# Start addresses of the SBUF tiles that TensorE reads: multiples of 512 and 2048 bytes in an attention, experts and gated-MLP kernel

## What was changed

Every tile gets an alignment for its start address in its partition, 32 bytes as the default. Tiles that TensorE reads in the attention get 512 bytes; the `stage`, `w_hi` and `w_lo` tiles of the MLP, the first tile of the experts (`w1_raw`), the first of the MLP (`y_in`) and `k_raw` get 2048. The big tiles that follow these first ones are whole multiples of 2048 bytes long, so they lie at such multiples too. Within the attention the declarations are put in another order. No instruction is added or removed, and none works on other data.

```diff
-        def sb(name, shape, dt=F32, scope=ctx):
-            return scope.enter_context(nc.sbuf_tensor(name, shape, dt))
+        LINE = 512
+        PAGE = 2048
+
+        def sb(name, shape, dt=F32, scope=ctx, align=32):
+            return scope.enter_context(nc.sbuf_tensor(name, shape, dt, align_bytes=align))
...
-        ident = sb("ident", [P, P])
-        ones = sb("ones", [P, P], BF16)
-        before = sb("before", [P, P], BF16)
+        ident = sb("ident", [P, P], align=LINE)
+        ones = sb("ones", [P, P], BF16, align=LINE)
+        before = sb("before", [P, P], BF16, align=LINE)
...
-        wgo = sb("wgo", [P, KD, 2 * E])
+        wgo = sb("wgo", [P, KD, 2 * E], align=LINE)
...
-        stage = [[sb(f"stage_{w}{i}", [P, 512]) for w in "gvo"] for i in range(2)]
-        w_hi = [[sb(f"w_hi_{w}{i}", [P, 512], F32R) for w in "gvo"] for i in range(2)]
-        w_lo = [[sb(f"w_lo_{w}{i}", [P, 512], F32R) for w in "gvo"] for i in range(2)]
+        stage = [[sb(f"stage_{w}{i}", [P, 512], align=PAGE) for w in "gvo"] for i in range(2)]
+        w_hi = [[sb(f"w_hi_{w}{i}", [P, 512], F32R, align=PAGE) for w in "gvo"] for i in range(2)]
+        w_lo = [[sb(f"w_lo_{w}{i}", [P, 512], F32R, align=PAGE) for w in "gvo"] for i in range(2)]
...
-        k_raw = sb("k_raw", [P, TB // 2, H, 2, D], F32, att)
+        k_raw = sb("k_raw", [P, TB // 2, H, 2, D], F32, att, PAGE)
         k_in = sb("k_in", [P, TB // 2, 2, H, D], F32, att)
+        v_first = sb("v_first", [P, NT, HP, D], F32, att, LINE)
+        v_mid = sb("v_mid", [P, NT, HP, 2 * D], F32, att, LINE)
+        v_last = sb("v_last", [KO, NT, HP, D], F32, att, LINE)
+        q_in = [sb(f"q_in{i}", [P, DM], F32, att, LINE) for i in range(2)]
+        q_t = [sb(f"q_t{i}", [P, H, P], F32, att, LINE) for i in range(2)]
+        probs_p = [sb(f"probs{i}", [P, 2 * HK], F32, att, LINE) for i in range(4)]
+        probs = [t[:, :].rearrange("p (h j) -> p h j", h=2)[:, :, 0:NKEY] for t in probs_p]
+        p_t = [sb(f"p_t{i}", [P, 3, P], F32, att, LINE) for i in range(2)]
+        x_tile = [sb(f"x_tile{i}", [P, DM], F32, att, LINE) for i in range(2)]
+        x_t = sb("x_t", [P, KD, P], F32, att, LINE)
+        k_all = sb("k_all", [P, HP, NT, NKEY], F32, att, LINE)
...
-        w1_raw = sb("w1_raw", [P, KD, F], F32, moe)
+        w1_raw = sb("w1_raw", [P, KD, F], F32, moe, PAGE)
...
-        y_in = sb("y_in", [P, NT, DM], F32, mlp)
+        y_in = sb("y_in", [P, NT, DM], F32, mlp, PAGE)
```

More of the change, by code:

```diff
@@ L125, in attention_moe_gated_mlp @@
         att = ExitStack()
-        k_raw = sb("k_raw", [P, TB // 2, H, 2, D], F32, att)
+        k_raw = sb("k_raw", [P, TB // 2, H, 2, D], F32, att, PAGE)
         k_in = sb("k_in", [P, TB // 2, 2, H, D], F32, att)
-        k_sum = [sb(f"k_sum{i}", [P, NSUM], F32, att) for i in range(2)]
[L129 to L140, removed]
+        v_first = sb("v_first", [P, NT, HP, D], F32, att, LINE)
[9 more added lines that the diff above has]
+        k_all = sb("k_all", [P, HP, NT, NKEY], F32, att, LINE)
+        mean_w = [sb(f"mean_w{i}", [P, 2 * NSUM + 4], F32, att, LINE) for i in range(3)]
+        mean_end = sb("mean_end", [32, NSUM], F32, att, LINE)
+        bias = sb("bias", [P, 3, NKEY], F32, att, LINE)
+        k_sum = [sb(f"k_sum{i}", [P, NSUM], F32, att) for i in range(2)]
         neg_max = [sb(f"neg_max{i}", [P, 2], F32, att) for i in range(4)]
-        p_t = [sb(f"p_t{i}", [P, 3, P], F32, att) for i in range(2)]
         row_sum = [sb(f"row_sum{i}", [P, H], F32, att) for i in range(2)]
@@ L145, in attention_moe_gated_mlp @@
         row_inv = [sb(f"row_inv{i}", [P, H], F32, att) for i in range(2)]
-        x_tile = [sb(f"x_tile{i}", [P, DM], F32, att) for i in range(2)]
-        x_t = sb("x_t", [P, KD, P], F32, att)
         att.close()
         moe = ExitStack()
-        w1_raw = sb("w1_raw", [P, KD, F], F32, moe)
+        w1_raw = sb("w1_raw", [P, KD, F], F32, moe, PAGE)
         w2_raw = sb("w2_raw", [P, KF, DM], F32, moe)
```

## The program it belongs to

```python
# attention: B=2, H=8, S=768, D=64, block=32, window=16
k_sum = k.reshape(B, H, nb, block, D).max(axis=3)
v_sum = v.reshape(B, H, nb, block, D).mean(axis=3)
scores_l = where(|i - j| < window, scale * q @ k.T, -1e9)
scores_s = scale * q @ k_sum.T + log(block)
a = softmax(concat([scores_l, scores_s]))
x = (a @ concat([v, v_sum])).transpose(0, 2, 1, 3).reshape(1536, 512)
# experts: N=1536, D=512, E=8, F=1024, the best expert alone
e_idx = argmax(x @ w_gate)
out[mask] = gate_w * sigmoid(x @ w_output_gate)[e] * (relu(x[mask] @ w1[e]) @ w2[e])
# gated MLP: d_model=512, d_ff=1536
return (sigmoid(x @ w_gate) * (x @ w_val)) @ w_out
```

## Baseline

| | |
|---|---|
| median of 3 runs | 665.33 us (663.78 to 666.37) |
| profiled execution: time, span | 664.47 us, 662.7 us |
| TensorE matmuls busy | 607.6 us, 92% of the span |
| TensorE weight loads busy | 499.4 us, 75% |
| VectorE busy | 298.0 us, 45% |
| ScalarE busy | 258.8 us, 39% |
| GpSimd busy | 48.8 us, 7% |
| mean granted TensorE clock | 0.968 of full speed |
| HBM traffic | 102 GB/s over the span |

### Its profile

How to read it: one execution, slowest core, us unless ns; L and a number is a source line. 1 busy time by engine, 2 the same in 40 slices (tenths; PEclk the granted TensorE clock), 3 DMA queues, 4 the chain that set the end, 5 groups by cost and what they waited for, 6 DMA issues and landing times.

```text
span 662.7 us, 9896 instructions
## 1 busy us (share of the span) xinstructions
PE 607.6 (92%) x3104; PEld 499.4 (75%) x3105; DVE 298.0 (45%) x679; ACT 258.8 (39%) x559; POOL 48.8 (7%) x105
## 2 busy tenths in 40 slices
PE   3889999981879999999949999999999999999997
PEld 3487699971668888888737888888888888888885
DVE  6355366657632732552214434344434343433332
ACT  5376377741523522442204333343334333433321
POOL 4120200000111111111110000000000000000000
PEclk9999999995889999999978999999999999999999
DMA  7764022212761451011036432323433333433301
GB/s 188 168 155 131 22 65 63 63 49 84 252 251 45 151 183 47 32 42 47 32 98 213 126 94 77 94 82 103 141 94 95 95 96 95 159 95 95 96 16 63
DMA packets 90697, 67.87 MB, mean 102 GB/s; under 512 B 32112, under 2 KB 75120, under 8 KB 90672
## 3 DMA queue, kind: packets, MB, share of 16 engines
q1 hardware_dynamic: 86704, 57.32, 29.7%
q0 software_dynamic: 2240, 7.08, 3.1%
q10 hardware_dynamic: 1728, 3.15, 1.3%
HBM read 58.10 MB, written 9.70 MB: 102 GB/s over the span
## 4 chain that ended last, share of the span: by engine, by line
PE 85%; DMA 5%; ACT 4%; DVE 4%; issue 2%; SPq 0%; DVEq 0%; POOLq 0%
PE bank L1076 10%; PE bank L1075 10%; PE bank L1077 10%; PE bank L1088 5%; PE bank L1086 5%; PE bank L1087 5%; PE bank L1025 4%; PE bank L845 4%; PE bank L1027 4%; PE bank L1026 4%; PE bank L1006 3%; PE bank L1004 3%; PE bank L1005 3%; PE bank L853 2%; PE bank L1013 2%; ACT probs L582 2%
## 5 line engine op out<-in xcount | busy, mean ns | idle before, releaser
L1391 DVE TENSOR_TENSOR hid<-bank,sig 128x512 f32<-128x512 f32 x36 | 24.9, 692 | 143.9 <-PE bank L1077 143.9
L1075 PE MATMUL bank<-x_hi,w_hi_g 128*128 128x512 f32 x144 | 58.1, 403 | 0.9 <-DVE x_lo L1384 0.9
L1076 PE MATMUL bank<-x_lo,w_hi_g 128*128 128x512 f32 x144 | 57.7, 401 | 0.0
L1077 PE MATMUL bank<-x_hi,w_lo_g 128*128 128x512 f32 x144 | 57.7, 400 | 0.0
L1076 PE MATMUL bank<-x_lo,w_hi_v 128*128 128x512 f32 x144 | 57.1, 396 | 0.0
L1088 PE MATMUL bank<-w_hi_o,hid_lo 128*128 128x512 f32 x144 | 57.0, 396 | 0.0
L1086 PE MATMUL bank<-w_hi_o,hid_hi 128*128 128x512 f32 x144 | 57.0, 396 | 0.0
L1087 PE MATMUL bank<-w_lo_o,hid_hi 128*128 128x512 f32 x144 | 56.9, 395 | 0.0
L1077 PE MATMUL bank<-x_hi,w_lo_v 128*128 128x512 f32 x144 | 56.8, 394 | 0.0
L1075 PE MATMUL bank<-x_hi,w_hi_v 128*128 128x512 f32 x144 | 56.6, 393 | 0.0
L582 ACT ACTIVATE probs<-probs,neg_max 128x184 f32<-128x184 f32 x96 | 42.2, 439 | 28.4 <-DVE neg_max L1180 28.1
(11 more groups left out here) (192 smaller groups left out, 1184.3 us busy)
## 6 DMA issues: line engine op xcount, KB each, us to landing
stage_g<-in_moe_w_gate_dram SPq DMA_DIRECT2D x36, 256.0 KB, 3.4
stage_v<-in_moe_w_val_dram SPq DMA_DIRECT2D x36, 256.0 KB, 3.8
stage_o<-in_moe_w_out_dram SPq DMA_DIRECT2D x36, 256.0 KB, 2.7
w_raw<-in_moe_w_dram SPq DMA_DIRECT2D x6, 1024.0 KB, 5.0
w_raw<-in_moe_w_dram SPq DMA_DIRECT2D x3, 2048.0 KB, 9.2
q_in<-in_q_dram SPq DMA_DIRECT2D x12, 256.0 KB, 3.3
k_raw<-in_k_dram SPq DMA_DIRECT2D x6, 512.0 KB, 6.0
x_tokens<-x_tile SPq DMA_DIRECT2D x12, 256.0 KB, 2.2
```

The source lines that it names most:

```text
L1075: pe.matmul(bank[w][:, :], w_hi[u][w][:, cols], x2_hi[:, tg, kk, :], start=(kk == 0), stop=False)
L1076: pe.matmul(bank[w][:, :], w_hi[u][w][:, cols], x2_lo[:, tg, kk, :], start=False, stop=False)
L1077: last = pe.matmul(bank[w][:, :], w_lo[u][w][:, cols], x2_hi[:, tg, kk, :], start=False, stop=(kk == KD - 1))
```

## A guess before measuring

TensorE was taken as the bound, so only shorter matmuls could help. Of a possible 26 + 9 = 35 us (630 us), a little over a third, 13 us, gave 652 us, 8 in 10 between 630 and 667.

## On the chip

Change in run time: -1.6%.

The kernel after the change took 654.37 us (median of 4 runs, 652.51 to 654.92), the kernel before 664.56 us beside it. The ratio is 0.984, 95% interval 0.981 to 0.987: 10.2 us less, and between 8.6 and 12.8 us by the interval. The profiled execution of after has a span of 650.7 us, 12.0 us less than that of before.

A forecast was written before the change was run, and what follows sets the result against it.

The forecast's parts named there:

- a guessed share of a larger sum: MLP and experts: a little over a third, 13 us, of a 35 us excess taken as likeliest to go, giving 652 us.
- The step that failed: MLP output product 233 ns a matmul, experts' second product 228 ns; may differ because weight tiles start 352 and 448 bytes past 512.
- The prediction's sum: All excess goes: 1296 MLP matmuls x 20 ns + 624 of the experts x 15 ns = 35 us, time 630 us.
- the sum's lower term: The MLP only comes to the experts' 228 ns: 1296 matmuls x 5 ns = 6.5 us, time 659 us.
- The rival: Tiles at equal places modulo 2048 make reads collide: 5 ns on each of 1920 matmuls, 10 us, 675 us; slower: 0.12.
- The prediction's upper term: All excess goes, 26 us in the MLP and 9 us in the experts (624 matmuls x 15 ns), time 630 us.

## Afterwards

### Why the prediction was right in its size and wrong in its cause

- **Forecast.** It said 652 us with 630 to 667, faster with a chance of 0.58. Measured were 654.37 us, 10.2 us less than the 664.56 us of before. The bound was read rightly: in the MLP TensorE was busy for the whole of a window of 294.7 us, at a granted clock of 1.00, and the same work took 286.3 us afterwards. These 8.4 us are the main part of the 12.0 us by which the two profiled spans differ. That 652 came so close is in part luck: it was a guessed share of a larger sum, and the reason given for it was wrong.

- **The main cause.** The matmuls and weight loads are the same in number and shape; the mean distance from one matmul's start to the next fell from 233.5 to 226.7 ns in that window, and 1248 matmuls x 6.8 ns = 8.5 us. What the runs tie this to is the place of a product's moving tile against its stationary one. In the kernel before, the two lay 416 bytes apart (480 and 64 modulo 512), after the change 0. Putting 416 bytes of unused space into the old kernel, so that both lie at 480 modulo 512 and nothing of the MLP at a multiple of 64, gave the same 226.7 ns, the same 286.3 us, and 657.03 us in all; so a start at a multiple of 512 or 2048 bytes was not needed for it. The other direction holds too: moving the experts' stationary tiles by 32 bytes against their weights in the new kernel raised their first product from 226.5 to 233.5 ns, and moving them by 256 in the second left it at 228.1 (227.6 without). In the MLP's window of both traces the load of a stationary tile starts 3 ns after the matmul ahead of its own and takes 188 ns (medians). Every run moved the stationary tiles of a product together, so whether it is a matmul's own stationary tile that counts or the one loaded while it runs is not told apart.

- **The step that failed: the reason for the two distances.** The prediction saw that the MLP's matmuls were 233 ns apart and the experts' 228, of the same form, and put that down to the place of the MLP's weight tiles by itself. The comparison was the right one and the reading was wrong. The 228 ns were no level of their own: a block of 24 matmuls of the experts comes behind transposes, starts at distances of some 224 to 237 ns, and at a granted clock of 1.00 settles at 226.7 by its eleventh matmul, in the old kernel too (in one such block 231 ns over ten matmuls, then 226.7 over twelve), while the MLP's stream never settled there. With these tiles at a multiple of 64, as the experts' were, and the other operand 128 bytes off, the mean distance in the MLP was still 232.9 ns, and the kernel took 663.99 us, against 665.31 for the old kernel beside it. The experts' tiles are all whole multiples of 512 bytes long and follow one another, so they lie alike wherever the first one starts: moved together by 32 bytes they stayed at 227.5 and 228.1 ns, and with the stationary ones alone moved by 32 the first product took 233.5. The MLP's weights are declared in another place than its other tiles, with small tiles of odd sizes in between.

- **The size of the sum.** The prediction's sum has an excess of 20 ns in each matmul of the MLP and 15 in each of the experts, 35 us together, and it guessed that a little over a third, 13 us, would go. No run shows an excess of that size, or a settled distance of 233 - 20 = 213 ns. What went was 6.8 ns a matmul in the MLP and 0.5 ns in the experts; the settled distance is then 226.7 ns, and no placing tried here went below it. The measured gain is nearer the sum's lower term, the MLP coming down to the experts' distance (6.5 us forecast at 5 ns, 8.4 us measured at 6.8 ns).

- **The rival.** The prediction's case for a slower kernel was that equal places modulo 2048 make the reads of the two operands collide, for 10 us more. The opposite is so: with both at a multiple of 2048 the MLP had its 226.7 ns. No kernel here was slower for it.

- **The experts and the attention.** The prediction's upper term counted 9 us of gain for the experts. Their distances went from 227.0 to 226.5 and from 228.1 to 227.6 ns, some 0.3 us, as a block settled at 226.7 ns some three matmuls earlier; the window of the stage was 1.0 us shorter. Nothing was counted for the attention, and 2.0 us of the span's difference lie ahead of the first scores. Most of that is the scatter of two single executions: over four kernels with the new attention the scores start at 15.2 us in the mean, over three with the old one at 15.9. With k_raw alone at a multiple of 2048 the kernel took 663.84 us against 665.31, ratio 0.998 (0.997 to 0.9995), and the last k load at the start took 6.13 us instead of 7.11. As aligned loads took 5.7 to 6.9 us in five kernels and the others 7.1 to 7.2 in three, a part of under a microsecond is likely, and it is not told from scatter.

Why the place of the one tile against the other costs time no trace shows: the place was varied and the time measured, the mechanism was not seen. What was measured is the time: 226.7 or 233.5 ns by the place of the one tile against the other in the MLP, and 226.5 or 233.5 in the first product of the experts.

### What to carry to other kernels

Where matmuls with fresh weights follow one another without a gap, measure the distance of their starts and compare it between stages of the same form: a few ns that differ steadily (6.8 of 233.5 here, with the same work of VectorE and ScalarE) can point to where the operands lie. Leave out the first ten or so matmuls behind transposes, which took 224 to 237 ns here even with equal places. Then try the same start modulo 256 bytes for the moving and the stationary tiles of a product: here the distance settled at 226.7 ns with the two 0, 256 or 1024 bytes apart, and stayed at 232.9 to 233.6 ns with 32, 64, 128 or 416 (slices that begin at further multiples of 512 in the experts' tiles came to 226.7 as well). Do it for all products of an unbroken stream: single matmuls with equal places between unequal ones stayed at 232 ns. A common alignment is the simplest way, but a single pad between two groups of tiles gave the same 226.7 ns here. It was worth 6.8 of 233.5 ns, 3%, of a matmul of 512 columns in float32r, in a window where TensorE was busy for 294.7 of 294.7 us; other shapes and types were not measured.

### What was not expected of the hardware

- The price followed the difference of two addresses and hardly either of them: 0, 256 and 1024 bytes apart a stream settled at 226.7 ns, 32, 64, 128 and 416 bytes apart it stayed at 232.9 to 233.6 ns (means over the MLP, and the last 12 distances of the experts' blocks). VectorE and ScalarE do the same work in either case, 123 and 105 us of it in the MLP's window.
- An aligned stream is not quick at once. Behind transposes, at a granted clock of 1.00, the first three to ten matmuls of an expert's block came 224 to 237 ns apart, the rest 226.7 to the end. The MLP's stream with unequal places kept on at 228 to 240 ns (before, last window: all but two of the distances, the four over 260 ns left out).
- In either role of the weight tiles, stationary (gate, value) or moving (output), the price is nearly the same: 234.0, 233.0 and 233.6 ns before, 226.9, 226.7 and 226.7 after.
- Moving all tiles of the experts together from 0 to 32 made their blocks settle with the seventh and the eleventh matmul instead of the fourth and the seventh, some 0.5 to 1.0 ns in the mean distance. At 64 they settled as at 32.
- The third k load, with runs of 512 bytes, landed some 0.9 us sooner (6.3 against 7.2 us, means of five and three kernels, one execution each) where its target lies at a multiple of 512. Over the six k loads of a kernel the medians are 5.5 to 6.0 us against 6.0 to 6.1, so what holds for one load is small in the whole.
